# Another order for the last query tiles, and a small copy moved ahead of exponentials

## The diff under test

- `save_embedded` for the last unit but one is issued on ScalarE before the key sums' last copy and before the first two query exponentials, instead of between these two.
- VectorE normalises tile 15 before it centres the last half tile, instead of after.
- TensorE does the first half of tile 17's transposes before tile 16's numerators and the second half after them, instead of both halves after.
- Tile 17's numerators go to `pj[0]` and `pj[1]` instead of `nd`, and wait only for their exponentials; `invert_first` goes to `qt[0]` and the filler matmuls to `pj[2]`.
- The third routing group is placed behind tile 15's logits instead of tile 16's, and GpSimd makes its one-hot rows instead of VectorE.

```diff
--- before.py
+++ after.py
@@ -68,7 +68,6 @@
     HEADS = D // HD
     RANKED = [(0, 6), (6, 12), (12, 15), (15, 18)]
     LAST = len(RANKED) - 1
-    EARLY = LAST - 1
     TA = 8
     G3 = 3
     GROUPS = T // G3
@@ -312,6 +311,10 @@
 
             return 2 * BLOCKS * (chunk // BLOCKS) + BLOCKS + chunk % BLOCKS + 1
 
+        def sums_of(t, h):
+
+            return pj[h][:, :, :].rearrange("p a n -> p (a n)") if t == T - 1 else nd[:, h, :]
+
         def fetch(engine, n, part, expert=None):
 
             into = fetched(n)
@@ -484,7 +487,7 @@
                     weight_low(1, t - B_SLOT - 1)
                 if C_SLOT + 1 <= t < C_SLOT + 1 + WC:
                     weight_low(2, t - C_SLOT - 1)
-                for r in range(EARLY):
+                for r in range(LAST):
                     first, end = RANKED[r]
                     for i in range(first, end, 3):
                         if t == min(end + 4 + (i - first) // 3, T - 1):
@@ -631,7 +634,7 @@
                 pe.wait_ge(q_exp, n + 1)
                 if n < 2:
                     pe.wait_ge(kv_copied, UNITS)
-                else:
+                elif t < T - 1:
                     pe.wait_ge(x_set, t)
                 pe.wait_ge(ke_copied, (g + 1) * KD)
                 first_b, second_b = (0 if c <= MID else 1), (0 if c < MID else 1)
@@ -639,7 +642,7 @@
                     cols = slice(j * VE, (j + 1) * VE)
                     for sg in range(2):
                         for b, rows in zip((first_b, second_b), SIDES):
-                            last = nc.tensor.matmul(nd[rows, h, cols], qp[:, n % FR, sg, j, rows],
+                            last = nc.tensor.matmul(sums_of(t, h)[rows, cols], qp[:, n % FR, sg, j, rows],
                                                     kvs[:, g * KD + j, b, sg, h * VE:(h + 1) * VE],
                                                     start=sg == 0, stop=sg == 1)
                 last.then_inc(numerated, 1)
@@ -672,7 +675,7 @@
                 for t in range(first, end):
                     rows = row_b[:, t, :] if t < RANKED[LAST][0] else zero_b[:, t - RANKED[LAST][0], :]
                     for i in range(2):
-                        last = nc.tensor.matmul(pj[1][:, 0, 0:1], rows, til0_b[:, t, i:i + 1], start=t + i == 0,
+                        last = nc.tensor.matmul(qt[0][:, 0, 0:1], rows, til0_b[:, t, i:i + 1], start=t + i == 0,
                                                 stop=t + i == T)
                 if end == T:
                     last.then_inc(first_inverted, 1)
@@ -689,7 +692,7 @@
             def keep_busy(count, ones=ident):
 
                 for _ in range(count):
-                    nc.tensor.matmul(pj[0][:, 0, :], ones[:, :], ones[:, :], start=True, stop=True)
+                    nc.tensor.matmul(pj[2][:, 0, :], ones[:, :], ones[:, :], start=True, stop=True)
 
             pe.wait_ge(ones_set, 1)
             keep_busy(7, one_f)
@@ -700,11 +703,11 @@
             for m in range(KP + T + 2):
                 if m < KP + T:
                     project(m)
-                if m == KP + T:
-                    numerate(2 * (m - 2 - KP))
-                    numerate(2 * (m - 2 - KP) + 1)
                 if KP < m <= KP + T:
                     turn(2 * m - 2)
+                    if m == KP + T:
+                        numerate(2 * (m - 2 - KP))
+                        numerate(2 * (m - 2 - KP) + 1)
                     turn(2 * m - 1)
                 if 1 <= m <= KP:
                     accumulate(2 * m - 2)
@@ -724,8 +727,7 @@
                     if m == summed(u) + 2:
                         kv_embed(u)
             pe.wait_ge(moved0, LAST)
-            pe.wait_ge(early_rows, RANKED[EARLY][0])
-            pe.wait_ge(rows_set, RANKED[LAST][0] - RANKED[EARLY][0])
+            pe.wait_ge(early_rows, RANKED[LAST][0])
             invert_first(0, RANKED[LAST][0])
             keep_busy(4)
             rank_first()
@@ -954,7 +956,7 @@
                         save_kv(u)
                     if s == 2 * (summed(u) + 2):
                         save_turned(u)
-                    if s == 2 * (summed(u) + 3):
+                    if s == (2 * (summed(u) + 3) if u == UNITS - 1 else min(2 * (summed(u) + 3), KSTEPS + 1)):
                         save_embedded(u)
                 t, late = divmod(s - KSTEPS - 5, 2)
                 if late == 0 and 0 <= t < T - 1:
@@ -1110,7 +1112,7 @@
             def normalise_last(n):
 
                 t = T - 1
-                totals = strided(nd[:, n, (E, HD)[n]:(E, HD)[n] + 1], (VE, HEADS // 2))
+                totals = strided(sums_of(t, n)[:, (E, HD)[n]:(E, HD)[n] + 1], (VE, HEADS // 2))
                 dve.wait_ge(numerated, 2 * t + n + 1)
                 nc.vector.tensor_scalar(den[:, t % 2, n], totals, 1e-6, None, ALU.add
                                         ).then_inc(den_set, 1)
@@ -1121,7 +1123,7 @@
                     dve.wait_ge(x_in[t % XO], 16 * (t // XO))
                     dve.wait_ge(squared, t - XO + 1)
                     dve.wait_ge(l_set, t - XO + 1)
-                values = nd[:, n, 0:4 * VE].rearrange("p (j c) -> p j c", c=VE)
+                values = sums_of(t, n)[:, 0:4 * VE].rearrange("p (j c) -> p j c", c=VE)
                 x_half = nc.vector.tensor_tensor(xo[:, t % XO, :, n, :], values,
                                                  rec[:, t % 2, n].unsqueeze(2).to_broadcast([P, 4, VE]), ALU.mult)
                 x_half.then_inc(x_set if n else half_set, 1)
@@ -1176,7 +1178,7 @@
                 then(nc.vector.tensor_tensor(eq, lz, per_token(gs[:, 2, tt], n), ALU.is_equal))
                 then(nc.vector.tensor_tensor(eq, eq, per_expert(c_rev[:, :], n), ALU.mult))
                 dve.wait_ge(first_inverted, 1)
-                nc.vector.tensor_copy(source[:, 0:1], pj[1][:, 0, 0:1]).then_inc(first_source, 1)
+                nc.vector.tensor_copy(source[:, 0:1], qt[0][:, 0, 0:1]).then_inc(first_source, 1)
                 then(nc.vector.tensor_reduce(rs[:, 0, tt], eq, X, ALU.max))
                 nc.vector.tensor_tensor(hot_b[:, tt, 1:E], eq[:, :, 1:E], rs[:, 0, tt].unsqueeze(2).to_broadcast([P, n, E - 1]),
                                         ALU.is_equal).then_inc(hot_set, 1)
@@ -1194,7 +1196,7 @@
                 nc.vector.tensor_scalar(posi[:, 2, tt], posi[:, 0, tt], 7, None, ALU.logical_shift_right)
                 then(nc.vector.tensor_scalar(posi[:, 1, tt], posi[:, 0, tt], P - 1, None, ALU.bitwise_and))
                 rows_of = nc.vector.tensor_copy(rowf[:, tt], posi[:, 1, tt])
-                if r < EARLY:
+                if r < LAST:
                     rows_of.then_inc(placed, 1)
                 else:
                     then(rows_of)
@@ -1207,10 +1209,13 @@
             for s in range(2 * (KP + T + 1)):
                 m, odd = divmod(s, 2)
                 t = m - 2 - KP
+                if s == STEPS - 1:
+                    normalise(t)
                 if s < STEPS:
                     centre(s)
                 if odd and t >= 0:
-                    normalise(t)
+                    if s != STEPS - 1:
+                        normalise(t)
                     dve.wait_ge(x_set, t + 1)
                     logits(t)
                 if s == 4:
@@ -1228,11 +1233,9 @@
                     first, end = RANKED[r]
                     if s == 2 * (KP + end + 1) + 1:
                         route(r)
-                    if s == 2 * min(KP + end + 3, KP + T) + 1:
+                    if s == 2 * min(KP + end + 3, KP + T - 1) + 1:
                         place(r)
                         choose_first(r)
-                        if r == EARLY:
-                            rows(first, end)
             for n in range(2):
                 normalise_last(n)
                 if n == 0:
```

## The program it belongs to

```python
def phi(x):
    proj = np.einsum('bhsd,df->bhsf', x, w_phi)
    proj = proj - np.max(np.abs(proj), axis=-1, keepdims=True)
    return np.concatenate([np.exp(proj), np.exp(-proj)], axis=-1)
q_p, k_p = phi(q), phi(k)
kv = np.einsum('bhsf,bhsd->bhfd', k_p, v)
z = np.sum(k_p, axis=2)
x = einsum('bhsf,bhfd->bhsd', q_p, kv) / (einsum('bhsf,bhf->bhs', q_p, z)[..., None] + 1e-6)
...
expert_idx = np.argmax(xn @ en.T / tau, axis=1)      # x as 2304 tokens x 512
out[mask] = gate_w[mask, None] * (np.maximum(x[mask] @ w1[e], 0.0) @ w2[e])   # each expert e
...
h = np.maximum(np.maximum(x @ w1, x @ w2), x @ w3)   # 512 -> 768
return h @ w_out
```

## The kernel as it stood

| what | value |
|---|---|
| time, median of 3 runs | 794.53 us (794.34 to 795.23) |
| time of the profiled execution | 797.76 us |
| its span | 796.0 us |
| TensorE matmul busy | 776.5 us (98%) |
| VectorE busy | 353.0 us (44%) |
| ScalarE busy | 242.5 us (30%) |
| GpSimd busy | 265.5 us (33%) |
| chain that ended last | PE 89%, DVE 5%, issue 2%, DMA 1%, ACT 1% |

### One profiled run, no edit

How to read it: one execution, slowest core, us unless ns; L and a number is a source line. 1 busy time by engine, 2 the same in 40 slices (tenths; PEclk the granted TensorE clock), 3 DMA queues, 4 the chain that set the end, 5 groups by cost and what they waited for, 6 DMA issues and landing times.

```text
span 796.0 us, 16877 instructions
## 1 busy us (share of the span) xinstructions
PE 776.5 (98%) x6536; PEld 697.4 (88%) x6536; DVE 353.0 (44%) x683; ACT 242.5 (30%) x483; POOL 265.5 (33%) x261
## 2 busy tenths in 40 slices
PE   8999999789999999999999999999999999999996
PEld 7998988778888888888888889989999899999994
DVE  6676899775454354444544552212302223022120
ACT  6787766524221245022232200121111112111111
POOL 2131324337691599355565960010010000100001
PEclk9999999999999999999999999999999999999999
DMA  7754373136743366134334303010011100100001
GB/s 206 245 159 171 94 228 108 56 91 228 254 156 133 119 239 238 60 134 177 128 138 154 137 15 70 25 44 24 27 40 27 40 26 17 49 0 13 28 1 40
DMA packets 51846, 82.41 MB, mean 104 GB/s; under 512 B 6528, under 2 KB 28160, under 8 KB 51008
## 3 DMA queue, kind: packets, MB, share of 16 engines
q1 hardware_dynamic: 37008, 38.56, 15.3%
q10 hardware_dynamic: 10752, 31.56, 11.0%
q0 software_dynamic: 4016, 11.29, 4.3%
HBM read 65.39 MB, written 16.01 MB: 102 GB/s over the span
## 4 chain that ended last, share of the span: by engine, by line
PE 89%; DVE 5%; issue 2%; DMA 1%; ACT 1%; POOLq 0%; POOL 0%; DVEq 0%; SPq 0%; ACTq 0%
PE up L822 9%; PE up L824 9%; PE up L823 9%; PE hp L764 6%; PE yp L791 6%; PE hp L765 6%; PE hp L766 6%; PE yp L789 6%; PE yp L790 6%; PE kv L593 4%; PE pj L567 3%; PE ht L774 3%; PE nd L642 2%; PE op L838 2%; PE op L840 2%
## 5 line engine op out<-in xcount | busy, mean ns | idle before, releaser
L430 POOL TENSOR_TENSOR w<-raw,w 128x512 fp32r<-128x512 f32 x144 | 181.2, 1298 | 151.3 <-ACT w L942 148.8
L942 ACT CAST w<-raw 128x512 fp32r<-128x512 f32 x144 | 80.6, 619 | 187.7 <-DMA raw<-w 161.2
L535 POOL DMA_INDIRECT out<-os_,tag_s x18 | 17.5, 972 | 298.2 <-ACT os_ L1038 256.0
L1404 DVE TENSOR_TENSOR m<-up,m 128x384 f32<-128x384 f32 x36 | 20.1, 557 | 174.4 <-PE up L824 174.4
L822 PE MATMUL up<-yh,w 128*128 128x384 f32 x288 | 96.8, 336 | 0.0
L824 PE MATMUL up<-yh,w 128*128 128x384 f32 x288 | 96.4, 335 | 0.0
L823 PE MATMUL up<-yl,w 128*128 128x384 f32 x288 | 96.3, 334 | 0.0
L764 PE MATMUL hp<-w,xh 128*128 (+1 forms) x200 | 80.8, 404 | 1.3 <-DVE xl L1282 1.3
L1023 ACT COPY m<-up 128x384 f32<-128x384 f32 x36 | 17.4, 482 | 210.6 <-PE up L824 210.6
L789 PE MATMUL yp<-w,hh 128*128 (+1 forms) x200 | 80.5, 402 | 0.0
L765 PE MATMUL hp<-w,xl 128*128 (+1 forms) x200 | 78.6, 393 | 0.0
(11 more groups left out here) (211 smaller groups left out, 1440.8 us busy)
## 6 DMA issues: line engine op xcount, KB each, us to landing
raw<-w ACTq DMA_DIRECT2D x24, 1024.0 KB, 7.0
raw<-w SPq DMA_DIRECT2D x8, 1024.0 KB, 6.4
ys<-yo SPq DMA_DIRECT2D x25, 256.0 KB, 2.9
raw<-wx ACTq DMA_DIRECT2D x6, 1024.0 KB, 6.0
kr<-kx SPq DMA_DIRECT2D x24, 192.0 KB, 4.2
vs<-v SPq DMA_DIRECT2D x24, 192.0 KB, 3.9
qr<-qx SPq DMA_DIRECT2D x18, 256.0 KB, 4.2
xd<-xo SPq DMA_DIRECT2D x18, 256.0 KB, 2.8
```

The costliest lines, as they stand in the source:

```text
L430: nc.gpsimd.tensor_tensor(half(m, LO)[:, cols], fetched(m)[:, cols], half(m, HI)[:, cols], ALU.subtract).then_inc(w_low, 1)
L942: nc.scalar.copy(half(n, HI)[:, cols], fetched(n)[:, cols]).then_inc(w_hi, 1)
```

## Timing with the edit

Faster: a run takes 0.55% less time than it did.

The kernel after took 793.26 us (median of 19 runs, 791.20 to 797.18). Nineteen runs of the kernel before took 797.58 us (794.34 to 800.14). The ratio is 0.9945, with a 95% interval of 0.9932 to 0.9958: about 4.4 us less, give or take 1.0. The three runs of before that stood ahead of the prediction (794.34, 794.53, 795.23) are among these nineteen, and 794.34 is the lowest of all.

The account below looks back on a forecast made before the run. TensorE, nearly never idle, was taken to bound the kernel around the change, VectorE close behind. Copy 0.9 plus end of the queries 3.5 (net of VectorE's 0.5) made 4.4 us, so 790.1 us, range 788.7 to 791.7.

Parts of the forecast that it names:

- Step 1: Hand-over from keys to queries: the small ScalarE copy goes before the exponentials, removing TensorE's whole 0.94 us wait, say 0.9.
- Step 2: End of the queries: normalising tile 15 first removes TensorE's idle 3.06 us; last half normalised near 158.9, gain 3.5 us.
- Step 3: End of the queries: VectorE gives back about 0.5 us, as placing the third group precedes tile 16's normalising.
- Step 4: Whole kernel: the summed gain of 4.4 us taken off the level of before, 794.53 us, giving 790.1 us.
- way to no gain: TensorE: shifted pauses put two more stretches at 1.2 GHz, about 2.6 us each, giving 795.3 us; within 0.2%: 0.05.

## Looking back

### Why the predicted gain was right and the predicted time wrong

**The main cause of the outcome.** The change makes the kernel about 4.4 us faster (793.26 us against 797.58, ratio 0.9945, 0.9932 to 0.9958), by taking two waits of TensorE out of a stretch in which everything behind follows it. With the small ScalarE copy moved and nothing else, the hand-over from keys to queries took 7.33 us instead of 8.24. With the new order at the end of the queries and the copy in its old place, the way from the first query numerators to the first expert matmul took 87.67 us; with the old order it took 90.32 us where TensorE's clock held, and 91.40 and 91.94 us where it fell. The forecast time of 790.1 us missed because the gain was subtracted from a level, 794.53 us, that the kernel before does not have on the whole.

**Step 1, the copy: 0.9 us, right.** The forecast took the whole wait of 0.94 us, since TensorE leads through the query tiles. With the copy alone moved, 0.91 us were gained, and the 15 query tiles behind kept them (67.67 us against 67.69).

**Step 2, the end of the queries: the place was right, but its 3.5 us are two things.** The forecast had tile 16's numerators start 1.35 us earlier (measured from the first query numerators they did: 71.86 us against 73.20), the transposes and exponentials hidden beside them, tile 17's numerators no longer waiting for the old banks, and 0.5 us given back by VectorE. The traces of before and after differ by 3.7 us here. At full clock on both sides only 2.65 us are the order of the work (90.32 against 87.67, both with one half of the change alone). Of these, putting the normalising back behind the centring lost 1.34, and putting tile 17's sums back into the old banks lost 1.04; if the parts add up, about 0.3 is left for the transposes and for the placing of the third group. These were not measured by themselves. The other 1.1 us of the 3.7 is the clock. In the profiled execution of before the clock fell 1.1 us behind the end of the 3.06 us idle, and the 64 matmuls there took 3.17 us instead of 2.25. The forecast put the 2.25 into its sum for the kernel after, and so counted the clock's recovery as if every run of before had lost it. In three executions with that idle time the clock fell twice; in five executions with the change's order of transposes, where the longest idle time there was 0.58 us (1.23 in one, 1.82 in another), it never fell. So the change also removes this loss, as far as eight executions show, but in some runs there was none to remove.

**Step 3, VectorE gives 0.5 us back: not seen at the end.** VectorE was 0.5 us late for tile 16 (its numerators end at 155.69, the normalising begins at 156.21), but by the last half tile it waited for TensorE again, 0.33 us. The end is TensorE's, through tile 17's second numerators. These ended about 0.2 us later than in the forecast's sum, as the second half waited for its exponentials (1.17 and 1.26 us for the two halves, 2.25 together in the forecast). The two misses, 0.5 us too much for VectorE and 0.2 too little for TensorE, nearly make up the 0.24 us between the forecast's 3.5 and the measured 3.74:

```profile
153.44 2.25 PE nd L645 x64
155.69 0.59 PE qt L628 x4
156.28 1.17 PE pj L645 x32
...
157.45 1.26 PE pj L645 x32
...
159.22 0.47 DVE xo L1127
...
159.71 2.57 DMA xd<-xo
...
163.31 3.70 DMA xt<-xd,source
```

These rows are the chain of waits of the kernel after: start, us, what. In the run with the copy alone moved, the chain of the old order at full clock went through VectorE instead, where the third group's one-hot rows stood between tile 16's logits and tile 17's normalising:

```profile
157.10 0.26 DVE lgz L1108
...
158.88 0.58 DVE row_b L1204 x3
159.46 0.08 DVE den L1115
...
160.68 0.47 DVE xo L1125
```

**Step 4, the level: this is the step that failed.** The forecast subtracted 4.4 us from 794.53 us, the median of three runs within 0.9 us of each other, and gave a range of 3 us around 790.1. But the kernel before has no level that narrow. Over nineteen runs it took 794.34 to 800.14 us, median 797.58, and those three runs were among its four lowest. 797.58 less 4.4 is 793.2, and 793.26 was measured. The failed term of the sum is thus the level: it was 3 us too low. The profiled execution of before had shown it: it took 797.76 us, 3.2 us above the three.

Two things here are luck or open. The three early runs do not look like a chance draw: of 73 later runs of the same kernel only four lie at or below 795.23 us and none below 795.03. What set the three apart no run shows. And without them the median of before is 798.24 us, 5.0 us above 793.26; that the forecast's 4.4 meets the measured 4.3 so closely is partly luck, and the interval on it is 1.0 us to either side.

What makes the level can be read in the traces. Pieced together from a quick case of each stretch, the kernel before would span 72.31 + 8.24 + 90.32 + 622.15 = 793.0 us. The time of an execution is 1.76 us above its span, so that is 794.8, near the level of the three runs (an estimate from these rows; two of the three lie 0.3 and 0.4 us below it, and the start of the keys was 0.3 us quicker in one trace). The same sum for the kernel after is 72.31 + 7.33 + 87.66 + 622.15 = 789.45, which is 791.2 us, the lowest of its nineteen runs. The forecast of 790.1 us lay 1.1 us below even that, and 0.8 of it is the gain: 4.4 us with the clock's share, subtracted from runs whose level, by this estimate, left room for the 3.56 us of order (0.91 + 2.65) alone.

Above such a quick case three things come and go in executions, with or without the change:
- The keys' stage ends late: the last key sums begin at 72.31 to 74.69 us. Part of it is the clock at the start of the program. The first 16 matmuls of the projection take 1.16 us where it has risen and 2.08 where it is low throughout. The rest are waits of TensorE in the middle of a chunk's sums (0.36 to 1.46 us, in seven of eight traces). They stand 256 instructions, or a multiple, apart, each ends 1.40 to 1.51 us after a packet of instructions has landed, and the program waits for no data there, so late instructions are the likely reason. Take these waits and the start of the second projection (7.03 to 8.27 us) off the position of the last key sums, and 64.9 to 65.2 us remain in seven traces. In the eighth, with the fetches on another queue, 65.9 remain, and there the second projection ran at the low clock and took 0.92 us more.
- The clock at the end of the queries falls after the long idle time: 1.1 and 1.6 us. The change takes this one away.
- The clock around the first expert matmuls is low in four of eight traces: 1.5 to 1.9 us. The kernel after was one of them, with matmuls 0.43 us apart instead of 0.23.

**The forecast's way to no gain** was that the shifted pauses would put two more stretches at 1.2 GHz, at 2.6 us each. It did not come: the one low stretch of the kernel after stands where before had one. The price was also too high. A granted clock of 0.76 over 7 us is a loss of 1.7 us (7 times 0.24), and such a stretch cost 1.5 to 1.9 us.

The Trainium skill says in "TensorE: Matmul & The Clock Gate", section "What's actually happening", that a monitor of recent activity gates TensorE between 1.2 and 2.4 GHz, and that it runs free of the kernel's start, so that where a kernel's matmuls fall in its beat differs from run to run. The traces agree as far as they go: the same 3.06 us of idle time cost nothing in one execution and 1.6 us in another, and at the start of the program the clock rose at 3.9 us in one and at 6.6 us in another. No run here changed the beat itself, so this stays an explanation that fits.

**What stays open.** Why the packets of instructions land late in some executions, and whether TensorE waits for them, no run tested: moving the weight fetches to another queue left a wait of 1.06 us, but these fetches still ran beside them, and a run without them was not tried. And the interval on 4.4 us is 1.0 us to either side, too wide to tell the 3.56 us of order (0.91 + 2.65) from the 4.4 with the clock's share by times alone; that division rests on the traces.

### What to carry to other kernels

A gain read from waits is a difference, and here it was good to within the measurement. A time is that difference plus a level, and three runs do not give the level: compare them with the profiled execution, and where it lies 3 us above them, widen the range or move its centre before subtracting anything.

When a wait that the change removes is followed by matmuls at a low clock, keep the clock's share of the gain apart (3.17 against 2.25 us here) and weigh it by how often the clock falls. Never subtract it in full from runs whose level leaves no room for it.

Before a wait is put down to a load, see whether the program waits for that load at this very instruction. Here waits put down to late values stood in the middle of a chunk's sums, where the program waits for nothing, and giving the values a queue with less in it left a wait of 1.06 us.

### What the runs showed of the hardware

- An idle time of 3.06 us on TensorE, at the same place of the same instruction order, was followed by 64 matmuls in 3.17, 3.88 and 2.25 us in three executions. Idle times of 0.50 us (four executions) and 1.82 us (one) were each followed by 2.25 us. In all of them the granted clock was 1.00 during the idle time itself; where it fell, it fell 1.1 us (3.17) and 0.1 us (3.88) after the matmuls had begun again.
- The stretch from the first expert matmul to the end, 622 us long, repeated within 0.1 us in four executions (622.11 to 622.18) and was 1.5 to 1.9 us longer in the other four, with the granted clock at 0.50, that is 1.2 GHz, in about the first 3 to 4 us of it and at 1.00 behind.
- The same 16 matmuls (64*128 64x128 f32) took 1.16 us at a granted clock of 1.00 and 2.08 us at 0.50.
- TensorE stopped for 0.36 to 1.46 us at three places of its instruction stream, 256 instructions or a multiple of 256 apart, in seven of eight traces; each time it went on 1.40 to 1.51 us after a 16 KB packet of the queue "instruction" had landed.
